# Expert units of 512 tokens with the two matmul stages interleaved, and the low part of w2 on VectorE

**Trace summary.** The page is one execution under the profiler, slowest core; times in us unless marked ns, Lnnn a source line. Parts: engine busy times, 40 slices in busy tenths (PEclk is TensorE's granted clock), DMA queues, the critical chain, the costliest instruction groups (busy, mean ns, idle before and its releaser), DMA issues. The chain is left out here.

```text
span 2361.7 us, 55985 instructions
## 1 busy us (share of the span) xinstructions
PE 2230.4 (94%) x15678; PEld 2075.8 (88%) x15678; DVE 1851.1 (78%) x4187; ACT 1233.8 (52%) x2380; POOL 1638.6 (69%) x1677
## 2 busy tenths in 40 slices
PE   7999999999998984899999999995789999999998
PEld 5888888888886984799999999995789999999997
DVE  3888888888887669777777777777977777777775
ACT  2111111111110226877777777774777787878775
POOL 1999999999997123267666676764127777777775
PEclk8999999999999556999999999998899999999999
DMA  3111111111110224011111111114101111111111
GB/s 105 45 53 50 47 53 50 48 52 50 53 50 25 89 111 142 11 38 38 43 40 43 41 40 43 38 43 139 26 15 42 41 42 43 40 42 43 41 42 27
DMA packets 95450, 119.44 MB, mean 51 GB/s; under 512 B 14640, under 2 KB 81203, under 8 KB 95284
## 3 DMA queue, kind: packets, MB, share of 16 engines
q1 hardware_dynamic: 76788, 81.72, 11.5%
q0 software_dynamic: 18624, 37.30, 6.3%
HBM read 82.41 MB, written 37.46 MB: 51 GB/s over the span
## 5 line engine op out<-in xcount | busy, mean ns | idle before, releaser
L322 ACT ACTIVATE uparts<-us 128x540 fp32r<-128x540 f32 x64 | 41.9, 654 | 589.2 <-PE bank L351 463.8
L1044 POOL DMA_INDIRECT out<-orow,idx x194 | 257.2, 1326 | 101.0 <-issue 56.9
L1034 POOL DMA_INDIRECT xg_a<-token_rows,pick x194 | 200.1, 1031 | 161.9 <-issue 109.5
L1010 POOL TENSOR_TENSOR w2s_a<-w_whole,w2s_a 128x1024 fp32r<-128x1024 f32 x97 | 233.6, 2409 | 110.0 <-DVE w2s_a L1186 108.8
L1034 POOL DMA_INDIRECT xg_b<-slot_rows,pick x194 | 190.4, 981 | 147.2 <-SPq L1013 80.9
L1201 DVE SCALAR_TENSOR_TENSOR ht_a<-bank,ht_a 128x512 fp32r<-128x512 f32 x388 | 249.1, 683 | 52.6 <-ACT ht_a L1162 52.6
L1201 DVE SCALAR_TENSOR_TENSOR ht_b<-bank,ht_b 128x512 fp32r<-128x512 f32 x388 | 248.7, 683 | 0.7 <-ACT ht_b L1162 0.6
L414 DVE TENSOR_TENSOR tmp<-bank,consts 90x512 f32<-90x512 f32 (+1 forms) x320 | 197.0, 616 | 51.2 <-POOL yb L498 38.2
L1077 PE MATMUL bank<-ht_a,w2s_a 128*128 128x256 f32 x776 | 228.1, 294 | 0.0
L1077 PE MATMUL bank<-ht_b,w2s_b 128*128 128x256 f32 x776 | 227.2, 293 | 0.0
L497 POOL TENSOR_TENSOR side<-tmp 90x256 f32<-90x256 f32 (+1 forms) x320 | 212.3, 664 | 18.0 <-DVE tmp L416 13.5
(11 more groups left out here) (193 smaller groups left out, 7396.6 us busy)
## 6 DMA issues: line engine op xcount, KB each, us to landing
slot_rows<-srow SPq DMA_DIRECT2D x49, 258.0 KB, 3.1
us<-xc SPq DMA_DIRECT2D x64, 180.0 KB, 2.4
vs<-vc SPq DMA_DIRECT2D x64, 180.0 KB, 2.3
xe<-xc SPq DMA_DIRECT2D x64, 180.0 KB, 2.3
token_rows<-arow SPq DMA_DIRECT2D x18, 640.0 KB, 2.9
raw_a<-w1a SPq DMA_DIRECT2D x8, 512.0 KB, 7.4
w_whole<-w2a SPq DMA_DIRECT2D x8, 512.0 KB, 7.5
raw_b<-w1b SPq DMA_DIRECT2D x8, 512.0 KB, 7.5
```

The lines of the kernel that those rows point to most:

```text
L322: nc.scalar.activation(uparts[:, r, 0].rearrange("p s n -> p (s n)"), us[:, r].rearrange("p s n -> p (s n)"), ACT.Copy).then_inc(u_hi, 1)
L1010: ops.tensor_tensor(w2s[:, r, 1, :], w2_whole[:, bass.ds(at, FF)], w2s[:, r, 0, :].bitcast(F32), ALU.subtract).then_inc(w2_staged, 1)
L1034: nc.gpsimd.indirect_dma_start(xg[:, 2 * r + c, :], None, source, bass.IndirectOffsetOnAxis(ap=pick[:, 2 * g + c:2 * g + c + 1].bitcast(U3 ...
L1044: nc.gpsimd.indirect_dma_start(target, bass.IndirectOffsetOnAxis(ap=idx2[:, 2 * r + c:2 * r + c + 1].bitcast(U32), axis=0), orow[:, 2 * r ...
```

**Old kernel.**

| | before |
|---|---|
| time, median of 3 | 2366.82 us (2365.91 to 2368.56) |
| profiled execution: time, span | 2363.83 us, 2361.7 us |
| mean granted TensorE clock | 0.95 |
| PE busy | 2230.4 us (94%) |
| DVE, ACT, POOL busy | 1851.1, 1233.8, 1638.6 us |

**Reference program.**

```python
def _moe_ref(x, w_gate, w1, w2):            # x: 22912 x 128, w1: 8 x 128 x 1024, w2: 8 x 1024 x 128
    logits = x @ w_gate
    expert_idx = np.argmax(logits, axis=1)
    ...                                      # gate_w: softmax probability of the chosen expert
    for e in range(E):
        mask = expert_idx == e
        h = np.maximum(x[mask] @ w1[e], 0.0)
        out[mask] = gate_w[mask, None] * (h @ w2[e])
# the second layer also multiplies by sigmoid(x @ w_output_gate)[token, e]
```

**Change tried.** A unit is now either a "quad" of 512 tokens or a "single" of 256. With these shapes there are 41 quads first and then 15 singles, 56 units in place of 97 pairs. The routing computes where each expert's quads and singles lie. In a quad the hidden dimension is walked in 8 groups: TensorE alternates one group of the first stage of unit i with one group of the second stage of unit i-1; a matmul has 512 columns. The hidden tile `ht` is no longer doubled. Staging the high part of w2 moves from VectorE to ScalarE, and the low part of w2 is computed on VectorE in both layers. The gating chain of the first layer is cut into parts that are placed between the hidden groups.

```diff
+QUADS = (-(-NTOK // 256) - E) // 2
+SINGLES = PAIRS_FILLED - 2 * QUADS
+UNITS = QUADS + SINGLES
...
-            link(V.tensor_scalar(e8i["pad_i"][:, :], e8i["cnt_i"][:, :], 8, 8, ALU.logical_shift_right,
-                                 ALU.logical_shift_left))
-            link(V.tensor_copy(e8["padded"][:, :], e8i["pad_i"][:, :]))
-            link(V.tensor_tensor_scan(e8["ends"][:, :], e8["eight1"][:, :], e8["padded"][:, :], 0.0,
                                       ALU.mult, ALU.add))
-            link(V.tensor_tensor(e8["base"][:, :], e8["ends"][:, :], e8["padded"][:, :], ALU.subtract))
...
+            link(V.tensor_scalar(e8i["pairs_i"][:, :], e8i["cnt_i"][:, :], 8, None, ALU.logical_shift_right))
+            V.tensor_copy(e8["pairs"][:, :], e8i["pairs_i"][:, :])
+            link(V.tensor_scalar(e8i["quads_i"][:, :], e8i["pairs_i"][:, :], 1, None, ALU.logical_shift_right))
+            link(V.tensor_copy(e8["quads"][:, :], e8i["quads_i"][:, :]))
...
+            link(V.scalar_tensor_tensor(mine, slots, 0.0, per_expert["more"], ALU.is_ge, ALU.mult))
+            link(V.tensor_tensor(shift, mine, per_expert["offset"], ALU.add))
+            link(V.tensor_tensor(slots, slots, shift, ALU.add))
...
-    ht = sb(f"ht_{tag}", [P, 2, 2, FC * 256], F32R, stack=stack)
+    ht = sb(f"ht_{tag}", [P, 2, FC * 512], F32R, stack=stack)
...
-                if first and on(i, 0):
-                    split_w2(pool, nc.gpsimd, i, r)
...
+            def layer1(u, g, r):
+                if g == 0:
+                    pe.wait_ge(x_kept, u + 1)
+                    pe.wait_ge(w1_staged, 2 * u + 2)
+                wait(pe, hid_lo, groups_before(u) + g - 3)
+                per = 1 if quad(u) else 2
+                n = 512 // per
+                for h in range(per):
+                    f = g * per + h
+                    mm = product(bank[:, g % 4, h * n:(h + 1) * n], [w1s[:, r, a, f * P:(f + 1) * P] for a in range(2)],
+                                 [xt[:, r, a, 0:n] for a in range(2)], True, True)
+                mm.then_inc(hid_done, 1)
+
+            def layer2(u, g, r):
+                if g == 0:
+                    pe.wait_ge(w2_staged, u + 1)
+                    wait(pe, y_kept, u)
+                pe.wait_ge(hid_lo, groups_before(u) + g + 1)
...
+                mm.then_inc(hid_read, 1)
...
             def body(i, half, r):          # TensorE
+                for g in range(groups):
+                    if on(i, 0):
+                        layer1(i, g, r)
+                    if on(i, 1):
+                        for k in range(g * behind // groups, (g + 1) * behind // groups):
+                            layer2(i - 1, k, 1 - r)
+                    if g == 0 and on(i, 2):
+                        turn_rows(i - 2, r)
+                    if g == 2 and on(i, -1):
+                        turn(i + 1, half + r, 1 - r)
...
+            def keep_hidden(u, g):         # ScalarE
+                act.wait_ge(hid_done, groups_before(u) + g + 1)
...
+                    act.wait_ge(hid_read, groups_before(u - 1) + g + 1)
...
+                nc.scalar.activation(ht[:, 0, 512 * g:512 * g + 512], bank[:, g % 4, :],
+                                     ACT.Relu).then_inc(hid_hi, 1)
+
+            def keep_y(u, r):
+                n = P * tiles_of(u)
+                act.wait_ge(hid_read, groups_before(u + 1))
+                wait(act, rows_turned, u - 1)
+                nc.scalar.activation(yt[:, r, 0:n], bank[:, 5, 0:n], ACT.Copy).then_inc(y_kept, 1)
...
             def body(i, half, r):          # ScalarE
                 if on(i, 2):
+                    keep_y(i - 2, r)
+                for g in range(groups):
+                    if on(i, 0):
+                        keep_hidden(i, g)
+                    if g == 0 and on(i, 0):
+                        stage_w2(i, r)
+                    if g == 1 and on(i, -1):
+                        stage_w1(i + 1, 1 - r, 0)
+                    if g == groups // 2 and on(i, -1):
+                        keep_x(i + 1, 1 - r)
+                    if g == groups // 2 and on(i, 2):
+                        if not first:
+                            keep_rows(i - 2, half - 1, r)
+                        elif closes_set(i - 2):
+                            exps(i - 2)
+                    if g == groups - 2 and on(i, -1):
+                        stage_w1(i + 1, 1 - r, 1)
...
+            AT = {8: {1: (0,), 2: (1,), 3: (2,), 4: (3,), 5: (4,), 6: (5,), 7: (6, 7, 8)},
+                  4: {1: (0, 1), 2: (2, 3), 3: (4, 5, 6, 7, 8)}}
 
             def body(i, half, r):          # VectorE
+                groups = 8 if quad(i) else 4
+                for g in range(groups):
+                    if on(i, 0):
+                        keep_hidden(i, g)
+                    if g == 1 and on(i, 0):
+                        split_w2(dve, V, i, r)
+                    if g == groups // 2 and on(i, -1):
+                        keep_x(i + 1, 1 - r)
+                    if first and on(i, 2) and closes_set(i - 2):
+                        for part in AT[groups].get(g, ()):
+                            choose(part, i - 2)
```

More of the change, by code:

```diff
@@ L158, in build @@
         dest = sb("dest", [P, Q], stack=last)
-        expert_at = sb("expert_at", [P, T2], I32, stack=last)
+        expert_at = sb("expert_at", [P, UNITS], I32, stack=last)
         w_space = Space(nc, low)
@@ L796, in route @@
     based = keep[:, :, 0:nq]
-    slots, mine = (w[:, 0:NE].rearrange("p (q e) -> p q e", e=E) for w in whole[0:2])
+    slots, mine, shift = (w[:, 0:NE].rearrange("p (q e) -> p q e", e=E) for w in whole)
     cols = {k: sb(f"{k}_{tag}", [P, Q], stack=stack) for k in ("slot_f", "row_f", "less_row", "tile_f", "value")}
     ints = {k: sb(f"{k}_{tag}", [P, Q], I32, stack=stack) for k in ("slot_i", "row_i", "tile_i")}
[L800 to L803, removed]
+    e8 = {k: sb(f"{k}_{tag}", [P, E], stack=stack) for k in (
+        "eight1", "pairs", "quads", "quad_ends", "quad_starts", "until", "since", "taken", "less_lim", "singles",
+        "single_ends", "single_starts", "offset", "beyond", "more")}
+    e8i = {k: sb(f"{k}_{tag}", [P, E], I32, stack=stack) for k in ("cnt_i", "pairs_i", "quads_i")}
+    cmp = sb(f"cmp_{tag}", [P, UNITS, E], stack=stack)
+    ex_f = sb(f"ex_f_{tag}", [P, UNITS], stack=stack)
     NSTEP = nq // UNR
@@ L900, in _ @@
+            V.tensor_tensor(e8["more"][:, :], e8["beyond"][:, :], e8["offset"][:, :], ALU.subtract)
             for c in range(4):
@@ L904, in _ @@
             link(ins)
+            per_expert = {k: e8[k][:, :].unsqueeze(1).broadcast_to([P, nq, E]) for k in ("more", "offset")}
+            link(V.scalar_tensor_tensor(mine, slots, 0.0, per_expert["more"], ALU.is_ge, ALU.mult))
+            link(V.tensor_tensor(shift, mine, per_expert["offset"], ALU.add))
+            link(V.tensor_tensor(slots, slots, shift, ALU.add))
             link(V.tensor_tensor(mine, slots, member[:, 0:nq, :], ALU.mult))
@@ L943, in _, with quad, tiles_of, first_tile @@
                 V.tensor_tensor(dest[:, :], far[:, :], late[:, :], ALU.add)
+def quad(u):
+    return not isinstance(u, int) or u < QUADS
+def tiles_of(u):
+    return 4 if quad(u) else 2
+def first_tile(u):
+    return 4 * u if quad(u) else 4 * QUADS + 2 * (u - QUADS)
+def groups_before(u):
+    return 8 * u if quad(u) else 8 * QUADS + 4 * (u - QUADS)
+def tiles_in(u, half):
+    if isinstance(u, int):
+        return sum(tiles_of(k) for k in range(u, -1, -2))
+    return 4 * half + 4
+def set_of(u):
+    return u if quad(u) else QUADS + (u - QUADS) // 2
+def closes_set(u):
+    return quad(u) or (u - QUADS) % 2 == 1 or u == UNITS - 1
 def mixture(nc, sem, sb, stack, tag, bank, weights, const, gate_s, member, pick, dest, expert_at, source,
@@ L955, in mixture @@
     names = ("turned", "x_hi", "x_kept", "w1_staged", "w2_hi", "w2_staged", "hid_done", "hid_hi", "hid_lo",
[L956 to L959, removed]
+             "hid_read", "y_kept", "rows_turned", "shifted", "exped", "chain", "rows", "issued", "padding")
+    (turned, x_hi, x_kept, w1_staged, w2_hi, w2_staged, hid_done, hid_hi, hid_lo, hid_read, y_kept,
+     rows_turned, shifted, exped, chain, rows_ready, issued, padding_out) = (
         sem(f"m_{n}_{tag}") for n in names)
@@ L977, in mixture, with expert, split_w2 @@
         rows_out = [sem(f"rows_out{r}_b") for r in range(2)]
[L978 to L982, removed]
+        orow = sb("orow", [P, 8, D], stack=stack)
+        where = sb("where", [P, Q], I32, stack=stack)
+    STEPS = UNITS + 2
+    HEAD = 3
+    LOOPED = (QUADS - 2 - HEAD) // 2
     def skewed(eng, body):
-        for i in range(3):
+        for i in range(HEAD):
             body(i, i // 2, i % 2)
[L987 to L990, removed]
+        with eng.Fori(0, LOOPED) as m:
+            for k in range(2):
+                body(2 * m + HEAD + k, m + (HEAD + k) // 2, (HEAD + k) % 2)
+        for i in range(HEAD + 2 * LOOPED, STEPS):
             body(i, i // 2, i % 2)
```

(139 more changed lines are left out.)

165 lines of the change are left out of this document (80 added, 85 removed).

**After the run.** Slower: a run takes 6.4% more time than it did.

The changed kernel takes 2517.06 us (median of 4, 2515.26 to 2517.61) against 2366.36 us: 1.0636 times the time before, 95% interval 1.0617 to 1.0654. The prediction had the direction but not the size: 2422 us, range 2335 to 2485. The profiled execution took 2517.51 us (span 2515.7 us, mean granted clock 0.942).

A forecast was written before the change was run, and what follows sets the result against it. TensorE was taken to bound both expert layers. Terms: -90 matmuls, +82 boundary, +45 gating chain, +30 small units, +22 routing, sum +89, taken as +55 us: 2422 us, range 2335 to 2485.

The forecast's parts named there:

- The direction: Whole kernel: slower than before, chance 0.74; same 0.05, faster 0.21.
- the gain of the wider matmuls: Expert layers: 48 matmuls of 512 columns replace 96 of 256, saving 1.1 us per 512-token unit, 90 us in all.
- the discount from +89 to +55: Whole kernel: the summed +89 us is lowered to +55 because the waits partly hide one another.
- the 256-token units: The 15 small units in each layer: four groups for the same staging plus w2, about 1 us each, 30 us.
- the routing: Both routings: a dozen more eight-element operations and three full passes each, about 11 us, 22 us in all.
- The waits of the 512-token units: TensorE in both expert layers: 82 us at unit boundaries plus 45 us for the first layer's gating chain.
- The boundary of the 512-token units: Last hidden group and y copy queue on ScalarE behind w1 staging; TensorE waits about 1.0 us, 82 us over 82 units.
- if that share is hidden behind longer streaming, 512 columns take an estimated 0.217 us: Expert matmuls: the 0.013 us on top of 256 columns' streaming was supposed hidden at 512, saving 90 us.
- The gating chain in the first layer: The turn of rows waits for the chain ending on VectorE behind the last hidden subtraction: 1.1 us more, 45 us.

**Why the prediction was wrong in size.**

**Main cause.** The kernel became 151 us slower (2366.36 to 2517.06 us) because TensorE, the only full engine before, now waits at the boundary of every unit for ScalarE's and VectorE's in-order queues. Changing nothing but the order of work (the copy of the result y and the next unit's w1 ahead of the last hidden group on ScalarE, the end of the gating chain ahead of it on VectorE, and in the 256-token units x and w1 of the next unit a group earlier on all three engines) took the changed kernel to 2419.61 us: 97 of the 151 us, with the same work on every engine. The reordering at the end of a unit gave 77 us of them; the 512-token units of both layers alone fell by 79. The profiled span then exceeds the one before by 56 us: the two stretches with a routing hold about 30 us, the first layer's 256-token units 40 and the second's 6, less 21 us that the 512-token units now gain.

**Which steps failed.** The direction was right. The forecast of 2422 us was 95 us short, and four of its terms failed: the gain of the wider matmuls was put 39 us too high, the discount from +89 to +55 took off 34 us, the 256-token units were put 33 us too low and the routing 9. The waits of the 512-token units were put 17 us too high (127 forecast, 110 measured); with that the five come to 98 us.

**The boundary of the 512-token units: right, with the wait at another link.** The prediction said that the now single hidden tile puts the last hidden group and the copy of y behind the last second-stage matmul, with w1 staging queued ahead of them, and that TensorE waits 1.0 us a unit for this. Without waits a unit would take an estimated 12.3 us in the first layer and 11.75 in the second: two old pairs (12.92 and 12.37) less the 0.62 us that the matmuls save. It took 14.03 and 12.93 us, so the waits come to about 1.7 and 1.2 us, where 2.1 (with the gating chain) and 1.0 were forecast. The longer wait is for the staging of w1 itself (TensorE idle for 0.58 us until it was done), the one for y is about 0.2 us. New order on ScalarE alone brought the second layer's unit to 12.19 us; a wait for y of some 0.3 us stays.

**The gain: too large by 39 us.** The step "if that share is hidden behind longer streaming, 512 columns take an estimated 0.217 us" failed. A 512-column matmul was issued every 0.227 us: 0.213 us for its columns at the granted 2.4 GHz and 0.014 on top, the same share as the 0.013 us of the 256-column one. So only the halved count pays: 48 x (0.24 - 0.227) = 0.6 us a unit, 51 us over 82 units and not 90. The step carried the convolution's fp32 matmuls (0.215 us for 256 columns) over to fp32r ones, a form that the trace before had shown only at 256 columns. The Trainium skill (TensorE: Matmul & The Clock Gate, "Back-to-back issue gap") gives 518 cycles for 512 columns and 262 for 256 as the gap of an isolated matmul, 6 on top at either width, and about 131 ns for 512 columns in a stream of weight loads and matmuls. Here, with a weight load for each matmul, the rows show 545 and 288 cycles, so about 32 on top, again at either width; they differ from both figures, and the measurement decides.

**The gating chain in the first layer: right, but half as dear.** Predicted 1.1 us a unit on top of the 1.0. By the estimate above the first layer's unit waits about 0.55 us longer than the second's. With ScalarE's order alone mended the first layer's unit rose to 14.30 us, with TensorE idle 1.3 to 1.4 us for the chain's last operation; with the chain moved ahead of the last hidden group too it fell to 12.84.

**The 256-token units: half of the cost missed.** Forecast 30 us for both layers, measured 63: 44 in the first and 19 in the second. The forecast counted the staging that ScalarE has to do. In the second layer what bound was when: x and w1 of the next unit are made only in the second half of a unit of four groups, behind hidden groups that wait for TensorE. With the order at the end of a unit mended the kernel took 2439.98 us. Staging w2 earlier on top of that changed nothing (2438.58 us), as ScalarE's idle time only moved behind it; staging one of w1's two parts earlier instead changed nearly nothing (2438.60), because w1 on ScalarE and x on VectorE then became ready within 0.04 us of each other. Making both ready a group earlier brought the second layer's unit from 7.1 to 6.21 us, the old pair's time. In the first layer three costs had no term in the forecast: the low part of w2 on VectorE (13 us, by putting it back on GpSimd), the wait for the gating chain at the close of every set of four tiles, and TensorE's clock. In the last of these runs (2419.61 us) the first layer's small units alternate between 6.48 and 10.95 us. The long one holds 2.5 us of idle time; after it 256-column matmuls came every 0.213 us, the 1.2 GHz level, for some 3 us, which is the other 1.9 us. The granted clock of the first layer's 256-token stretch was 1.00 before, 0.95 in the changed kernel and 0.89 in that run.

**The routing: about 31 us where 22 were forecast.** The new operations are visible as such: eight of the eight-element ones take 2.1 to 2.3 us each while GpSimd splits w1 (five did before; 0.16 to 0.17 us after that), and three new passes take 1.66 to 1.8 us each. From the scan to the reduction over slots the first routing takes 33.9 us where it took 24.4. Of the other 7 us, 3.5 lie between the first gather and the first expert matmul (9.1 us where it took 5.6; the first units now gather four tiles where a pair had two), and 2.8 had gone by before the scan. No run tested either.

**Adding up.** "As the waits partly hide one another I take +55" in place of the +89 just summed had no row behind it. By the measured sizes the sum is -51 for the matmuls, +110 for the waits and the start of the 512-token units (this is what is left of the 59 us lost there), +63 and +31, which is +153; the spans differ by 154.

**The part of the title about w2.** With the low part of w2 back on GpSimd in the first layer the changed kernel took 2501.02 us: the move to VectorE costs 16 us, 13 of them in the first layer's 256-token units, and nothing in the 512-token units. Some 4 of the 13 are two units in which the clock had fallen, which it did not do in that run.

**Left open.** No run moved the gating chain in the 256-token units, so what its wait and the clock behind it cost there is read from the trace alone. No run gave the hidden tile its second half back either: that it is the single tile that makes the queues late, and not the alternation of the two stages, is argued from the order of the queues and not shown.

**What to carry to other kernels.**

Halving the number of matmuls by widening them is worth only the fixed share of each, 0.013 us in this kernel. The round trip through two other engines at the end of each unit, which by the order of the queues comes from a buffer made single for the wider tile, cost here an estimated 1.2 to 1.7 us a unit and outweighed the 0.6 us saved. When engines are idle yet a unit got longer, read what stands ahead of the released operation in its engine's queue, and move everything that becomes ready together: moving one of two coinciding hand-overs shows nothing. Price a tail of smaller units by itself: per-unit work such as weight staging does not shrink with the unit, and the granted clock is worth reading there by itself too.

**What the runs showed of the hardware that was not expected.**

- fp32r matmuls at the granted 2.4 GHz are issued every 0.120 us for 256 columns and every 0.227 us for 512: the same 0.013 to 0.014 us on top at both widths.
- Eight-element VectorE operations whose inputs lie in SBUF take 2.1 to 2.3 us each during GpSimd's two-input operations (eight of those in 20.6 us) and 0.16 us once these end. This row of GpSimd's timeline in the changed kernel covers the slow ones:

```profile
892.86 20.57 POOL L831 TENSOR_TENSOR w_parts<-raw_a,w_parts 128x1024 fp32r<-128x1024 f32 x8 [8.16 <-ACT w_parts L862]
```

The Trainium skill (SBUF — State Buffer, "SBUF: two separate sides") calls the port pair that the two engines share an exclusive lock: for VectorE operations with two SBUF inputs, or in a two-port mode, whichever engine starts first keeps it for its whole instruction and the other blocks. The trace agrees for a chain of dependent operations, with one input or two: each takes nearly as long as one GpSimd operation (20.57 / 8 = 2.6 us). An operation that followed the one before it without a wait in between (`quads_i` behind `pairs`, `quad_starts` behind `until`) took 0.15 to 0.16 us even then.
